# Attention, token mixing and MLP on one core: maxima of |v| at other places of VectorE's order, zero fills ahead of everything, casts of the constants behind the first sums, GpSimd's first product free of the constants

## Chip, cores and metric

One core of a Trainium2 chip runs the whole program. The metric is the device time of one execution in microseconds (us). The profile is that of one execution; the runs shown are three others of the same kernel.

## The reference, cut to what matters

Three parts follow one another. The first is a delta-rule attention over 4 batches, 8 heads, 768 positions and 48 values per head; its result, as 4 x 768 x 384, goes through a mixing of tokens and channels with sines and cosines, and then through an MLP with a normalisation.

```python
k_n = k / (norm(k) + 1e-6)
for t in range(S):
    y[t] = q[t] @ state
    state = state + beta[t] * outer(k_n[t], v[t] - k_n[t] @ state)
x = y
theta = x @ w_theta
y = w_tok_r @ (x * cos(theta)) + w_tok_i @ (x * sin(theta))
u = x + y
x = u + relu(u @ w_ch)
out = x + relu(normalised(x) * g @ w_ch1) @ w_ch2
```

The change touches only the first twentieth of the first part.

## The kernel before, in words

The attention is cut into 24 chunks of 128 tokens (4 batches of 6), each with its 8 heads side by side. For every chunk the kernel inverts a 128x128 triangular matrix per head in six levels, on TensorE, with results taken out of PSUM by VectorE and ScalarE, and then carries a state from chunk to chunk. v is scaled before it is used by one number, the largest |v| over the whole input, so that 16-bit products keep their accuracy.

The order of the work is written out by hand. One loop over `g` from -6 (`FIRST`) to 22 runs on each engine (L1205 on VectorE, L1820 on GpSimd, L835 on TensorE, L1531 on ScalarE, L516 on SyncE), and each engine has a list of operations, `emit(g)`, in which `do(op, g + a)` does `op` for chunk `g + a` if that chunk exists. So at g = -6 only the earliest operations of chunk 0 run, at g = -5 a few more, and the full list from g = 0 on. Engines meet through semaphores alone, and each engine works strictly in the order of its list. A function `before(g)` adds work ahead of a step's list.

The names and lines of the prediction's steps:

- `load_kq` (L477, L478) loads k and q of a chunk into one of three buffers `kq`; `load_v_batch` (L496 to L501) loads all of v of a batch into one of two halves of `vall`, and for batches 2 and 3 waits until the maximum of batch 0 or 1 has been taken. `const` (L492) is a table of masks with the unit matrix, loaded third.
- GpSimd, `squares` (L1722): the product k*k of a chunk into `ksq`; `k_scale` and `q_scale` (L1727, L1732): small steps on the norms; `scaled` (L1747): k and q times their factors; `natural_lo` (L1754); `beta_masks` (L1738), which reads `const`; `tt1_pairs` and `tt1` (L1782, L1788), first steps of the inverse; `a_lo` (L1775).
- VectorE, `sums` (L1049), `largest_q` (L1053), `norm` (L1061), `stack_q` (L1067), `masked` (L1077 for u = 0 and 1, L1080 for u = 2 and 3), `z_evict` (L1088), `t_evict` (L1095). `zero_pads` (L1134) and the other zero fills (L1183 to L1186) clear gaps once. `part_max(b)` (L1138) is the maximum of |v| over batch b, 128 x 2304 values. At g = -1 the four maxima are joined (L1195), spread over the partitions with two small matmuls of TensorE (`largest_v`, L794 and L796), and turned into factors (L1199 to L1202).
- TensorE, `gram` (L646, L647), `transposes` and `transpose_q` (L623, L630), `t1_transpose` (L656), `level_z` (L673), `level_t` (L694), `level_tt` (L706, L708).
- ScalarE, `square_root` (L1420), `a_hi` (L1444, shown by its helper's line 1415), `stack`, `t1` and `tt_evict` (also L1415).

In VectorE's list of one step the places that matter stand in this order:

```python
do(masked, g + 3, 3)
do(z_evict, g + 2, 3)
solve(residual_of, g + 1)
do(t_evict, g + 2, 3)
do(z_evict, g + 3, 0)
```

Of the kernel before, what the change touches and what calls it, by code (L numbers as in the profile page):

```python
# [22 lines left out]
ALU = mybir.AluOpType  # L23
# [24 lines left out]
def delta_mix_mlp(nc, k_in, q_in, v_in, beta_in, w_theta_in, w_tok_r_in, w_tok_i_in, w_ch_in, g_in,  # L48
# [21 lines left out]
    with ctx:  # L70
        def sem(name):
            return ctx.enter_context(nc.semaphore(name))
# [13 lines left out]
        def sba(name, shape, dt):  # L86
            bytes_a.append(math.prod(shape[1:]) * (2 if dt == F16 else 4))
            return stage_a.enter_context(nc.sbuf_tensor(name, shape, dt))
# [9 lines left out]
        ident = const[:, 0:P]  # L98
        upper = const[:, P:2 * P]
        tt1_mask = const[:, 2 * P:3 * P]  # L100
# [25 lines left out]
        ident4096 = sba("ident4096", [P, P], F16)  # L126
# [10 lines left out]
        nat = [sba(f"nat{i}", [P, H, NAT], F16) for i in range(NCH - 2)]  # L137
# [8 lines left out]
        s_lo = sba("s_lo", [P, HD], F16)  # L146
# [3 lines left out]
        ident16 = sba("ident16", [P, P], F16)  # L150
        tt1_mask16 = sba("tt1_mask16", [P, P], F16)
# [4 lines left out]
        one_row = sba("one_row", [1, P], F32)  # L156
        end_a("ut_parts")

        zt = [sba(f"zt{i}", [P, H, P], F16) for i in range(LEVELS)]
# [99 lines left out]
        const_ld = sem("const_ld")  # L259
# [6 lines left out]
        consts16 = sem("consts16")  # L266
        pads = sem("pads")
# [123 lines left out]
        def second_half(tile, i):  # L391
            m = 2 << i
            return tile[:, :, :].rearrange("p h (k two j) -> p h k two j", two=2, j=m)[:, :, :, 1, :]
# [8 lines left out]
        FIRST, LAST = -6, STEPS - 1  # L402
# [18 lines left out]
        def do(op, n, *args):  # L421
            if 0 <= n < STEPS:
                op(n // NCH, n % NCH, *args)

        def solve(op, n, *args):

            if n < LAST:
                do(op, n, *args)
# [42 lines left out]
        def _(sp):  # L471
            def load_kq(n):

                i = n % RING
                if n >= RING:
                    sp.wait_ge(knq_ok, n - RING + 1)
                sp.dma_start(kq[i][:, 0, :], k_in[n]).then_inc(kq_in[i], 16)  # L477
                sp.dma_start(kq[i][:, 1, :], q_in[n]).then_inc(kq_in[i], 16)  # L478

            def load_v(n):  # L480
                if n >= RING:
                    sp.wait_ge(vs_ok, n - RING + 1)
                sp.dma_start(vraw[n % RING][:, :], v_in[n]).then_inc(v_ld[n % RING], 16)

            def store_y(n):
                sp.wait_ge(y_ok, n + 1)
                sp.dma_start(x_dram[n], y_t[n % 2][:, :]).then_inc(y_st[n % 2], 16)
# [8 lines left out]
            def load_v_batch(b):  # L496

                if b >= 2:
                    sp.wait_ge(vmax_own, b - 1)
                sp.dma_start(vall[:, b % 2, :, :],  # L500
                             v_in[b * NCH:(b + 1) * NCH].rearrange("n p d -> p n d")).then_inc(vall_ld[b], 16)  # L501
# [6 lines left out]
            def stage_b1_inputs():  # L508
                sp.wait_ge(vmax_own, B)
                for i in range(2):  # L510
                    sp.wait_ge(y_st[i], 16 * NCH // 2)
                sp.dma_start(xt[:, :, 0:HD], w_theta_in.rearrange("(s p) t -> p s t", p=P)).then_inc(wraw_ld[3], 16)
                sp.dma_start(xt[:, :, HD:2 * HD], w_ch_in.rearrange("(s p) t -> p s t", p=P)).then_inc(wraw_ld[3], 16)
                sp.dma_start(xn[:, :, :], x_dram[0:NCH].rearrange("n p d -> p n d")).then_inc(xn_ld, 16)

            for g in range(FIRST, LAST):  # L516
                if g == LAST - 3:
                    stage_b1_inputs()
                if g == -2:
                    for b in range(2, B):  # L520
                        load_v_batch(b)
                n = g + 5 + RING
                if RING <= n < STEPS:
                    load_kq(n)
                n = g + 2 + RING
                if RING <= n < STEPS:
                    load_v(n)
                if g >= 0:
                    store_y(g + 0)
# [511 lines left out]
        def _(dve):  # L1041
            v = nc.vector
# [88 lines left out]
            def zero_pads(x):  # L1131

                gaps = x[:, :, :].rearrange("p h (five w) -> p (h five) w", five=5)[:, :, D:P // 2]
                v.memset(gaps, 0.0).then_inc(pads, 1)  # L1134

            def part_max(b):
                dve.wait_ge(vall_ld[b], 16)
                v.tensor_reduce(vmaxes[:, b:b + 1], vall[:, b % 2, :, :].rearrange("p n d -> p (n d)"),  # L1138
                                AX.X, ALU.max, apply_absolute_value=True).then_inc(vmax_own, 1)
# [7 lines left out]
            def emit(g):  # L1147
                solve(state_sum, g)
                do(masked, g + 3, 0)
                do(masked, g + 3, 1)  # L1150
                do(norm, g + 5)
                do(z_evict, g + 1, 5)
                do(t_evict, g + 2, 1)
                solve(right_side, g + 1)
                do(z_evict, g + 2, 2)
                do(masked, g + 3, 2)
                do(t_evict, g + 2, 2)
                do(masked, g + 3, 3)
                do(z_evict, g + 2, 3)
                solve(residual_of, g + 1)  # L1160
                do(t_evict, g + 2, 3)
                do(z_evict, g + 3, 0)
                solve(solution, g + 1)
                do(z_evict, g + 2, 4)
                do(t_evict, g + 3, 0)
                do(sums, g + 6)
                do(stack_q, g + 4)
                do(z_evict, g + 3, 1)
                do(largest_q, g + 6)

            dve.wait_ge(const_ld, 16)
            v.tensor_copy(ident16[:, :], ident).then_inc(consts16, 1)
            v.tensor_scalar(ident4096[:, :], ident, 4096.0, None, ALU.mult).then_inc(consts16, 1)
            v.tensor_copy(tt1_mask16[:, :], tt1_mask).then_inc(consts16, 1)
            zero_pads(nat[0])
            dve.wait_ge(consts16, 3)

            def before(g):

                if g == -4:  # L1180
                    for x in nat[1:]:
                        zero_pads(x)
                    v.memset(s_lo[:, :], 0.0).then_inc(pads, 1)  # L1183
                    v.memset(one_row[:, :], 1.0).then_inc(pads, 1)
                    for lv, x in enumerate(zt):
                        v.memset(second_half(x, lv), 0.0).then_inc(pads, 1)  # L1186
                if g == -3:
                    dve.wait_ge(pads, ZEROS)
                    for b in range(2):
                        part_max(b)  # L1190
                if g == -1:
                    for b in range(2, B):
                        part_max(b)
                    dve.wait_ge(vmax_own, B)
                    v.tensor_reduce(vmax[:, 0:1], vmaxes[:, 0:B], AX.X, ALU.max).then_inc(vmax_own, 1)  # L1195
                    dve.wait_ge(vmax_tr, 1)
                    v.tensor_reduce(vmax[0:1, 5:6], bank_y[0:1, 0:P], AX.X, ALU.max).then_inc(vmax_top, 1)
                    dve.wait_ge(vmax_all, 1)
                    v.tensor_scalar(vmax[:, 4:5], bank_y[:, P:P + 1], TINY, 1.0 / VS, ALU.max, ALU.mult).then_inc(vscale, 1)  # L1199
                    dve.wait_ge(vscale, 1)  # L1200
                    v.reciprocal(vmax[:, 3:4], vmax[:, 4:5]).then_inc(vscale, 1)
                    v.tensor_scalar(vmax[:, 2:3], bank_y[:, P:P + 1], TINY, 2.0**-10, ALU.max, ALU.mult).then_inc(vscale, 1)  # L1202
                    dve.wait_ge(vscale, 3)
# [510 lines left out]
        def _(pool):  # L1714
# [42 lines left out]
            def scaled_v(b, c):  # L1757
                wait(pool, v_ld[c % RING], b, 16 * (NCH // RING), 16 * (c // RING + 1))
                if b == 0 and c == 0:
                    pool.wait_ge(vscale, 3)  # L1760
                wait(pool, r_ok, b, NCH, c)
                g_.tensor_tensor(vs_t[:, :], vraw[c % RING][:, :], vmax[:, 3:4].to_broadcast([P, HD]), ALU.mult)\
                    .then_inc(vs_ok, 1)
# [46 lines left out]
            def before(g):  # L1810

                if g == -4:
                    pool.wait_ge(pads, 1)
                if g == -3:
                    pool.wait_ge(pads, ZEROS)
                if g == -1:
                    scaled_v(0, 0)

            pool.wait_ge(const_ld, 16)
            for g in range(FIRST, LAST):  # L1820
                before(g)
                emit(g)
# [175 lines left out]
```

## Time and profile before

| what | value |
|---|---|
| median of three runs | 981.73 us |
| the three runs | 976.75, 981.73, 981.86 us |
| the profiled execution | 981.3 us |
| its span in the trace | 979.5 us |
| busy: TensorE, VectorE, GpSimd, ScalarE | 91%, 62%, 51%, 49% |
| mean granted TensorE clock | 0.983 of full speed |

The span runs from the first to the last recorded instruction; the 1.8 us between it and the execution's time lie around it. All starts in the rows are microseconds from the span's start. A row of the timeline has start, duration, engine, line, operation, what is written and read, and, in brackets, how long the engine stood idle before it and what ended that. The busy share of an engine is an average over all stages; the change lies in the first 60 us.

### The profile page before, as it was taken

The page shows a single profiled execution, that of the slowest core. Times are in us where ns is not written, and L with a number is a line of the kernel's source. Part 1 is how long each engine was busy: PE and PEld are TensorE (multiplying, and loading weights), DVE is VectorE, ACT ScalarE, POOL GpSimd, SP SyncE. Part 2 cuts the span into 40 slices and gives each one's busy share as a digit, 9 for nine tenths or more (in the row PEclk, how much of TensorE's full clock was granted, in tenths as well). Part 3 has the DMA queues.
Part 4 walks back from the last instruction along what each step waited for, and adds up shares of the span by engine and source line. Part 5 has one row for each costly group of instructions (what it writes and reads, how often), then busy time and mean ns, then how long its engine had stood idle before and what let it go on. Part 6 is the DMA issues. An engine that isn't in the chain of part 4 may idle for free.

```text
span 979.5 us, 26179 instructions
## 1 busy us (share of the span) xinstructions
PE 894.9 (91%) x10579; PEld 852.8 (87%) x10579; DVE 603.2 (62%) x941; ACT 478.7 (49%) x841; POOL 504.0 (51%) x460
## 2 busy tenths in 40 slices
PE   1679999999999987799898897989999999999998
PEld 1569988998998976799798897989999999999998
DVE  5679999899999875986719449256342333433421
ACT  2558888888988864643314224144232232222220
POOL 4859999999999852654525226141312222213110
PEclk9979999999999998799999999999999999999999
DMA  7311222122211031230200200242101001011000
GB/s 221 116 49 35 68 67 66 37 68 68 67 49 53 30 107 66 84 118 1 72 26 16 80 0 25 95 147 71 49 9 41 17 31 48 16 32 49 9 17 25
DMA packets 36529, 54.99 MB, mean 56 GB/s; under 512 B 6096, under 2 KB 32976, under 8 KB 36432
## 3 DMA queue, kind: packets, MB, share of 16 engines
q1 hardware_dynamic: 36432, 53.59, 17.2%
q8 instruction: 74, 1.21, 0.5%
q14 instruction: 23, 0.19, 0.1%
HBM read 39.42 MB, written 14.16 MB: 55 GB/s over the span
## 4 chain that ended last, share of the span: by engine, by line
PE 67%; DVE 14%; issue 10%; POOL 4%; ACT 3%; DMA 1%; DVEq 0%; SPq 0%; POOLq 0%; ACTq 0%
PE bank L848 11%; PE bank L850 11%; PE bank L849 11%; PE bank L788 4%; PE bank L673 3%; PE bank L708 3%; PE bank L706 3%; PE bank L694 3%; DVE r L1239 3%; PE bank L623 2%; PE bank L646 2%; PE bank L647 2%; DVE turns L1235 2%; PE bank L770 2%; DVE z L1247 1%
## 5 line engine op out<-in xcount | busy, mean ns | idle before, releaser
L1677 ACT ACTIVATE h_hi<-bank 128x384 fp32r<-128x384 f32 x96 | 47.2, 492 | 147.4 <-PE bank L850 147.2
L1364 DVE SCALAR_TENSOR_TENSOR h_lo<-bank,h_hi 128x384 fp32r<-128x384 f32 x96 | 53.3, 557 | 93.7 <-ACT h_hi L1677 93.6
L1088 DVE TENSOR_TENSOR zt<-bank,const 128x512 f16<-128x512 f32 x144 | 98.2, 682 | 17.6 <-PE bank L673 13.6
L848 PE MATMUL bank<-xn_hi,w_hi 128*128 128x384 f32 x288 | 96.3, 335 | 4.2 <-issue 2.6
L848 PE MATMUL bank<-wtok,z 128*128 128x384 f32 x288 | 97.0, 337 | 2.0 <-DVE z L1247 1.4
L1415 ACT ACTIVATE trit<-bank 128x512 f16<-128x512 f32 x144 | 85.4, 593 | 25.0 <-PE bank L708 22.6
L848 PE MATMUL bank<-h_hi,w_hi 128*128 128x384 f32 x288 | 96.3, 334 | 0.0
L850 PE MATMUL bank<-h_hi,w_lo 128*128 128x384 f32 x288 | 96.3, 334 | 0.0
L849 PE MATMUL bank<-wtok,z 128*128 128x384 f32 x288 | 96.3, 334 | 0.0
L850 PE MATMUL bank<-wtok,z 128*128 128x384 f32 x288 | 96.2, 334 | 0.0
L849 PE MATMUL bank<-h_lo,w_hi 128*128 128x384 f32 x288 | 96.2, 334 | 0.0
L850 PE MATMUL bank<-xn_hi,w_lo 128*128 128x384 f32 x288 | 96.2, 334 | 0.0
L849 PE MATMUL bank<-xn_lo,w_hi 128*128 128x384 f32 x288 | 96.2, 334 | 0.0
L1840 POOL TENSOR_TENSOR zf<-sincos,xn 128x768 f32<-128x768 f32 x24 | 45.6, 1901 | 62.4 <-ACT sincos L1563 62.4
L1372 DVE TENSOR_TENSOR o_t<-bank,x 128x384 f32<-128x384 f32 x24 | 13.4, 557 | 96.1 <-PE bank L850 96.1
L1095 DVE TENSOR_TENSOR tri<-bank,tri 128x512 f16<-128x512 f32 x96 | 65.5, 682 | 9.9 <-PE bank L694 9.8
L708 PEld LDWEIGHTS bank<-trit,zt 128*128 128x128 f16 x1152 | 54.1, 98 | 18.4 <-issue 1.4
L1846 POOL TENSOR_TENSOR ut_lo<-ut,ut_hi 128x384 fp32r<-128x384 f32 x24 | 25.4, 1064 | 69.7 <-ACT ut_hi L1415 69.7
L1256 DVE TENSOR_TENSOR ut<-bank,xt 128x384 f32<-128x384 f32 x24 | 13.4, 557 | 77.0 <-PE bank L850 70.9
L673 PE MATMUL bank<-tri,ahi 128*128 128x64 f16 x1152 | 58.5, 194 | 2.4 <-DVE tri L1095 1.4
L706 PE MATMUL bank<-trit,ident 128*128 128x512 f16 x144 | 56.0, 389 | 2.8 <-DVE zt L1088 2.8
L848 PEld LDWEIGHTS bank<-xn_hi,w_hi 128*128 128x128 f32 x288 | 54.1, 188 | 4.8 <-issue 4.8
(175 smaller groups left out, 2737.6 us busy)
## 6 DMA issues: line engine op xcount, KB each, us to landing
kq<-k_tokens SPq DMA_DIRECT2D x24, 192.0 KB, 2.6
kq<-q_tokens SPq DMA_DIRECT2D x24, 192.0 KB, 3.6
vall<-v_tokens SPq DMA_DIRECT2D x4, 1152.0 KB, 8.9
vraw<-v_tokens SPq DMA_DIRECT2D x24, 192.0 KB, 3.2
x_attention<-y_t SPq DMA_DIRECT2D x24, 192.0 KB, 3.0
xn<-x_attention SPq DMA_DIRECT2D x4, 1152.0 KB, 5.9
x_second<-ut SPq DMA_DIRECT2D x24, 192.0 KB, 1.9
x<-x_second SPq DMA_DIRECT2D x8, 576.0 KB, 4.2
```

Of the source, the lines that this page charges most:

```text
L673: x = mm(dst[:, h], ahi[n % W][:, h, :], src[:, h], start=(h == 0), stop=(h == H - 1))
L706: mm(dst, ident16[:, :], src, start=True, stop=False)
L708: x = mm(dst[:, h], zt[lv][:, h, :], src[:, h], start=(h == 0 and lv in TT_BY_VECTOR), stop=(h == H - 1))
L848: mm(dst, ah, bh, start=(start and k == 0), stop=False)
L849: mm(dst, ah, bl, start=False, stop=False)
L850: x = mm(dst, al, bh, start=False, stop=(stop and k == len(pairs) - 1))
L1088: v.tensor_tensor(first_half(zt[lv], lv), compact(bank_z, lv), mask, ALU.mult).then_inc(z_sb, 1)
L1095: v.tensor_tensor(t, compact(bank_t, lv), t, ALU.add).then_inc(t_sb, 1)
L1364: v.scalar_tensor_tensor(h_lo[:, f, :], banks[2 + f % 3][:, 0:TB], 0.0, h_hi[:, f, :].bitcast(F32), ALU.max, ALU.subtract).then_inc(hlo_ok, 1)
L1415: a_.activation(dst, src, ACT.Copy, scale=scale).then_inc(signal, 1)
L1677: a_.activation(h_hi[:, f, :], banks[2 + f % 3][:, 0:TB], ACT.Relu).then_inc(hhi_ok, 1)
L1840: g_.tensor_tensor(zf[s % 2][:, :, :], sincos[s % 2][:, :, :], xn[:, s, :].unsqueeze(1).to_broadcast([P, 2, HD]), ALU.mult).then_inc(zf_ok, 1)
```

## The change

Four things move. On VectorE all zero fills come before everything else, and the casts of the constants (with their wait on the load of `const`) move from the front to the beginning of step g = -5. The maxima of |v| leave the front of steps -3 and -1: batches 0 and 1 are taken in step -3 behind `masked(.., 3)`, batch 2 at the same place in step -2, and only batch 3 stays ahead of step -1. On SyncE the load of v's batch 2 is issued at the front of step -3, and that of batch 3 at the front of step -2, where both stood before. On GpSimd the wait for `const` moves from the front to step -4, so that the first products no longer stand behind it.

```diff
@@ SyncE
-                if g == -2:
-                    for b in range(2, B):
-                        load_v_batch(b)
+                if g in (-3, -2):
+                    load_v_batch(g + 5)
@@ VectorE, emit(g)
                 do(masked, g + 3, 3)
+                if g == -3:
+                    part_max(0)
+                    part_max(1)
+                if g == -2:
+                    part_max(2)
                 do(z_evict, g + 2, 3)
@@ VectorE, ahead of the loop
-            dve.wait_ge(const_ld, 16)
-            v.tensor_copy(ident16[:, :], ident).then_inc(consts16, 1)
-            v.tensor_scalar(ident4096[:, :], ident, 4096.0, None, ALU.mult).then_inc(consts16, 1)
-            v.tensor_copy(tt1_mask16[:, :], tt1_mask).then_inc(consts16, 1)
-            zero_pads(nat[0])
-            dve.wait_ge(consts16, 3)
+            for x in nat:
+                zero_pads(x)
+            v.memset(s_lo[:, :], 0.0).then_inc(pads, 1)
+            v.memset(one_row[:, :], 1.0).then_inc(pads, 1)
+            for lv, x in enumerate(zt):
+                v.memset(second_half(x, lv), 0.0).then_inc(pads, 1)
@@ VectorE, before(g)
-                if g == -4:
-                    for x in nat[1:]:
-                        zero_pads(x)
-                    v.memset(s_lo[:, :], 0.0).then_inc(pads, 1)
-                    v.memset(one_row[:, :], 1.0).then_inc(pads, 1)
-                    for lv, x in enumerate(zt):
-                        v.memset(second_half(x, lv), 0.0).then_inc(pads, 1)
+                if g == FIRST + 1:
+                    dve.wait_ge(const_ld, 16)
+                    v.tensor_copy(ident16[:, :], ident).then_inc(consts16, 1)
+                    v.tensor_scalar(ident4096[:, :], ident, 4096.0, None, ALU.mult).then_inc(consts16, 1)
+                    v.tensor_copy(tt1_mask16[:, :], tt1_mask).then_inc(consts16, 1)
+                    dve.wait_ge(consts16, 3)
                 if g == -3:
                     dve.wait_ge(pads, ZEROS)
-                    for b in range(2):
-                        part_max(b)
                 if g == -1:
-                    for b in range(2, B):
-                        part_max(b)
+                    part_max(3)
@@ GpSimd
                 if g == -4:
+                    pool.wait_ge(const_ld, 16)
                     pool.wait_ge(pads, 1)
...
-            pool.wait_ge(const_ld, 16)
             for g in range(FIRST, LAST):
```

## Rows read from the trace of the kernel before

**Rows 1.** The page's first line.
```profile
span 979.5 us, 26179 instructions
```

**Rows 2.** The chain of waits that ended last, 0 to 110 us: start, us, what.
```profile
1.78 4.96 DMA const<-masks
...
50.50 4.93 DVE vmaxes L1138 x2
```

**Rows 3.** Timeline of GpSimd, 0 to 60 us.
```profile
6.82 0.86 POOL L1722 TENSOR_TENSOR ksq<-kq 128x384 f32<-128x384 f32 x1 [6.38 <-DMA const<-masks]
...
9.19 0.82 POOL L1722 TENSOR_TENSOR ksq<-kq 128x384 f32<-128x384 f32 x1
...
20.33 0.83 POOL L1722 TENSOR_TENSOR ksq<-kq 128x384 f32<-128x384 f32 x1 [0.82 <-DMA kq<-q_tokens]
...
26.61 1.27 POOL L1782 TENSOR_TENSOR trit<-ahi,tt_mask 128x512 f16<-128x512 f16 x1 [5.12 <-ACT ahi L1415]
```

**Rows 4.** Timeline of SyncE: the issues of q's chunks 0 and 1.
```profile
1.32 0.42 SPq L478 DMA_DIRECT2D kq<-q_tokens  x1
...
2.72 0.43 SPq L478 DMA_DIRECT2D kq<-q_tokens  x1
```

**Rows 5.** DMA issues at 1.32 (chunk 0) and 2.72 (chunk 1): KB, us from issue to landing.
```profile
kq<-q_tokens SPq DMA_DIRECT2D x1, 192.0 KB, 2.5
...
kq<-q_tokens SPq DMA_DIRECT2D x1, 192.0 KB, 5.0
```

**Rows 6.** Instructions on `vall`: from issue to landing, all four loads.
```profile
DMA to landing us min/median/max: 6.1/8.9/9.8
```

**Rows 7.** Timeline of VectorE, 6 to 33 us.
```profile
6.91 0.85 DVE L1173 TENSOR_SCALAR ident<-const 128x128 f16<-128x128 f32 x1
...
7.91 0.33 DVE L1134 MEMSET nat<- 128x320 uint32 x1
...
11.52 1.69 DVE L1134 MEMSET nat<- 128x320 uint32 x5
...
13.55 1.64 DVE L1186 MEMSET zt<- 128x256 uint32 x6
...
19.67 5.00 DVE L1138 TENSOR_REDUCE vmaxes<-vall 128x1 f32<-128x2304 f32 x2
24.59 1.28 DVE L1077 TENSOR_TENSOR wk<-bank,beta_mask 128x512 f32<-128x512 f32 x2
...
27.32 0.69 DVE L1080 TENSOR_TENSOR wq<-bank,const 128x512 f32<-128x512 f32 x1 [0.16 <-PE bank L647]
32.55 0.69 DVE L1088 TENSOR_TENSOR zt<-bank,const 128x512 f16<-128x512 f32 x1 [4.53 <-PE bank L673]
```

**Rows 8.** Timeline of TensorE: last `gram` of step -3's start, first `level_t` of steps -3 and -2.
```profile
20.99 0.31 PE L647 MATMUL bank<-stk 128*128 128x128 f16 x1
...
34.02 0.63 PE L694 MATMUL bank<-zt,trit 128*128 128x64 f16 x8
...
44.64 0.40 PE L694 MATMUL bank<-zt,trit 128*128 128x64 f16 x8
```

**Rows 9.** Timeline of VectorE, 41 to 44 us.
```profile
41.98 0.68 DVE L1080 TENSOR_TENSOR wq<-bank,const 128x512 f32<-128x512 f32 x1
43.32 0.69 DVE L1088 TENSOR_TENSOR zt<-bank,const 128x512 f16<-128x512 f32 x1 [0.66 <-PE bank L673]
```

**Rows 10.** Stretches: us, busy PE, PEld, DVE, ACT, POOL (count), granted clock, DMA share, GB/s.
```profile
52.00:54.00 2.00, 0.00 (x0) 0.00 (x0) 2.00 (x2) 0.00 (x0) 0.00 (x0) 0.59 0.00 0
...
348.00:350.00 2.00, 0.90 (x16) 0.62 (x16) 0.00 (x0) 0.00 (x0) 1.22 (x1) 0.83 0.86 303
```

**Rows 11.** Timeline of VectorE: the first `masked` pair of steps -1, 0 and 1.
```profile
58.05 1.29 DVE L1077 TENSOR_TENSOR wk<-bank,beta_mask 128x512 f32<-128x512 f32 x2 [0.61 <-PE bank L647]
...
74.00 1.29 DVE L1077 TENSOR_TENSOR wk<-bank,beta_mask 128x512 f32<-128x512 f32 x2
...
87.83 1.29 DVE L1077 TENSOR_TENSOR wk<-bank,beta_mask 128x512 f32<-128x512 f32 x2
```

## Prediction

> **What bounds the kernel now.** I read the page first: it is a span of 979.5 us [rows 1] in which TensorE is the busiest engine, but an average over stages says nothing of the first 60 us, where the change lies. There I followed the chain of waits. It starts with a transfer, the constants, which hold the chain until 6.74 us (1.78 + 4.96), and later it runs through the maxima of |v|, of which the second pair stands on it with 4.93 us [rows 2]. So the reader should see three places at which the engines wait for work that isn't needed yet: the constants, the first pair of maxima (5.00 us from 19.67, [rows 7]) and the second pair. From step 0 on, the steps follow each other at 13.83 us (74.00 to 87.83, [rows 11]), whatever came before; no load from outside holds them, so what is gained ahead of step 0 should reach the end whole. The sum below is therefore one of three shifts.
>
> **First shift, the start.** GpSimd's first product began at 6.82, 6.38 us idle behind the constants [rows 3]. It needs only k and q of chunk 0: q, the later, was issued at 1.32 and took 2.5, so it is there at 3.8 [rows 4, 5]. With 0.86 us the product ends at 4.7. The zero fills now lie ahead of VectorE's first sum: 0.33 + 1.69 + 1.64 us [rows 7] and two small fills between 13.20 and 13.55, some 0.35, together 4.0 us; VectorE can start them at once, when it would otherwise wait, so they end near 4.8 and cost nothing. If the transfer of q were gone as cover, they would hold the sum for up to 4 us. The second product, of chunk 1, is next on GpSimd and needs q of chunk 1: issued at 2.72, 5.0 us, there at 7.72 [rows 4, 5]. Before, it began at 9.19 [rows 3]. Everything behind it on GpSimd (the small scales, then the product of k and q with their factors) stands in order, so the start gives 9.19 - 7.76 = 1.4 us, and not the 3 us by which the first product moves. The casts of the constants start at 6.75 on VectorE and end by about 8.1, ahead of the reciprocal that follows them (10.39 before, about 9.0 now); cover 0.9 us, cost nothing. At least 0 is gained here (the transfers decide all of it), at most 3.0 (the whole move of the first product); I take 1.4, since the landing of q is a row.
>
> **Second shift, the first pair of maxima.** TensorE's last `gram` matmul ahead of step -3's maskings ended at 21.30 (20.99 + 0.31, [rows 8]), but VectorE was in the pair until 24.6 and began to mask at 24.59 [rows 7]. With the pair behind `masked(.., 3)` the masking begins at 21.36: 3.23 us. What is late next? The chunk 3 product of GpSimd landed by its transfer at 20.33 [rows 3], and that transfer runs in a full queue, so I leave it there; its own 0.83 and a small scale behind it are done by about 21.5. `tt1_pairs` would start at 26.61 - 3.23 - 1.4 = 21.98 [rows 3]: later by 0.5, so the transfer is just covered. In the new place the pair takes 5.00 us from the end of the fourth masking, where VectorE sat idle for 4.53 us before `z_evict` at 32.55 [rows 7]. In the clock of before it ends at 27.95 + 5.0 = 32.95, so `z_evict` is 0.4 late and ends at 33.6; `level_t` started only at 34.02 [rows 8], behind TensorE's transposes. Nothing of it reaches the path. The load of v's batch 2 now stands ahead of `load_kq(5)` in SyncE's list, and waits for the first maximum, at about 25.9 in the new time. `load_kq(5)` waits for `scaled` of chunk 2 anyway, at about 29.9, and its data are wanted at step -1: no cost. The batch's load takes at most 9.8 us [rows 6], until 35.7, and is wanted at 38: no cost either, and batch 3 has longer.
>
> **Third shift, the second pair.** One of the two maxima stays ahead of step -1, one moves into step -2, so 2.5 us (half of 4.93, [rows 2]) leave the front of step -1. In step -2 it starts where the fourth masking ends, 42.6, and ends at 45.06 instead of leaving VectorE free for `z_evict` at 43.32 [rows 9]: 1.74 late. Of that 0.6 is hidden, since the result of `z_evict` was there at 44.01 and `level_t` took it at 44.64 [rows 8]. The other 1.15 runs on, for from there `level_t`, `t_evict`, the next `z_evict` and the next `level_z` follow each other with hardly a gap. So this move gives 2.5 - 1.15 = 1.3 us. Bounds: 0 (all of it comes back in step -2) and 2.5.
>
> **Sum.** 1.4 + 3.2 + 1.3 = 5.9 us of 981.3, the profiled execution's own time: **975.4 us**. That execution stands 0.4 under the median of the runs shown. The bounds of the terms together: 0 + 3.2 + 0 = 3.2 to 3.0 + 3.2 + 2.5 = 8.7.
>
> **TensorE's clock** is left out of that sum and needs a word. While the second pair of maxima ran (50.50 to 55.43, [rows 2]) TensorE waited, and the granted clock fell from 2.4 to 1.2 GHz within the stretch from 52 to 54 (0.59 in the mean, [rows 10]). Step -1, at the low clock for the most part, took 15.95 us from masking to masking (58.05 to 74.00) where the next took 13.83 with more work [rows 11]: a price of at least 2.1 us, and some 0.4 in front of it. After the change TensorE still stands idle there for the one maximum, 2.5 us, and what lies around it. The nearest row is the stretch from 348 to 350, where it was busy for 0.90 of 2 us and the clock fell too (0.83 in the mean, [rows 10]). So I let it fall again, and price its staying up as a rival.
>
> **The rivals.**
> *The clock stays at 2.4 GHz.* The idle time is about halved, which speaks for it; the row at 348 speaks against. Then 2.1 + 0.4 = 2.5 more is gained: 972.9 us. Chance 0.18.
> *The clock rises later, or code is late.* TensorE also starts at the low clock (the `gram` matmul takes 0.31 at 20.99, and `level_t` 0.63 at 34.02 against 0.40 at 44.64, [rows 8]). If the new idle places in steps -3 and -2 put that rise off by a step, the 2.1 us of a step at the low clock are paid: 977.5 us. Chance 0.14.
> *The start does not move.* If the transfers land later than in this one execution (they share the queue with the constants), the 1.4 go: 976.8 us. Chance 0.1.
> *The maxima and GpSimd hold each other up: slower.* The scaling of the unit matrix took 0.85 us at 6.91, exactly beside GpSimd's product from 6.82 to 7.68, for 128 values a partition [rows 3, 7]; so the two engines can block each other. Before, the maxima ran with GpSimd idle; now three of the four run beside `tt1`, `natural_lo` and `a_lo`, which are on the path. If each of these three made GpSimd wait for its whole length, 3 x 2.5 = 7.5 us would come back: 981.3 - 5.9 + 7.5 = 982.9 us. It decides from the point at which GpSimd loses more than 5.9 of the 7.5. Against it: the fills took the same 0.33 each with GpSimd idle or busy (0.33 alone, 1.69 for five). Chance 0.03.
> The Trainium skill's page SBUF — State Buffer, in its section on what grabs the shared ports, calls the port pair between VectorE and GpSimd an exclusive lock, and says that a reduction on this chip never contends for it; by that this rival would cost nothing. No row of before shows a long reduction beside a long product of GpSimd.
> *The rest of the program falls otherwise.* The three runs lie 5.1 us apart with nothing changed (976.75 to 981.86), so the stages behind can end up lower by about as much, 970.5 us. Chance 0.07. The forecast keeps 0.48.
>
> **How the numbers follow.** A measurement of this kernel can tell about 0.5% (4.9 us) from no change. The forecast, 5.9, is over that, but by 1.0 only; of its 0.48 I count 0.40 as faster. With the clock staying up (0.18) and the low tail (0.07) that makes 0.65. The late rise (gain 3.8) and the start that doesn't move (4.5) fall within 0.5%, as does the lock (1.6 over): 0.08 + 0.14 + 0.10 + 0.01 = 0.33. For slower by over 0.5% 0.02 is left. The range reaches from 971.0 (nearly the low tail) to 978.2 (the sum's lower bound, 3.2): outside lie the lock, most of the low tail, and a little more.
>
> **What would show it.** GpSimd's first product near 3.9 and its second at about 7.8; the first maskings near 20.0; the pair of maxima right behind the fourth masking, at about 23.4, and `z_evict` waiting for nothing there; `tt1_pairs` near 22.0; `level_t` of step -2 about 3.5 us before its 44.64 (4.6 less the 1.15); the one maximum of step -1 ending about 5.9 us before 55.4; steps of 13.83 us from then on. I am wrong if `tt1_pairs` waits for the scale behind the chunk 3 transfer, if a reduction or a product beside it is longer than its row here, if the second product isn't tied to q's landing, or if the gain at step 0 is there and gone at the end.

## The result and the profile after

The changed kernel takes 976.16 us in the median of 20 runs (971.23 to 982.12), the kernel before 981.84 us in the median of 20 (975.15 to 984.99). The ratio is 0.9946 with a 95% interval of 0.9929 to 0.9963: 5.3 us faster, between 3.6 and 7.0 (the two medians lie 5.7 apart). The forecast was 975.4 us, 5.9 us faster. The profiled execution of the changed kernel has a time of 974.67 us and a span of 972.9.

In the changed kernel VectorE's lines lie one to three lower in most of `emit`: L1076 is what L1077 was, L1087 what L1088 was, L1137 what L1138 was, L693 what L694 was. GpSimd's lines are the same. First GpSimd's timeline of the changed kernel (start, us, engine, line, operation; in brackets the idle time and what ended it):

```profile
3.91 0.83 POOL L1722 TENSOR_TENSOR ksq<-kq 128x384 f32<-128x384 f32 x1 [3.48 <-DMA kq<-q_tokens]
...
7.77 0.83 POOL L1722 TENSOR_TENSOR ksq<-kq 128x384 f32<-128x384 f32 x1 [1.86 <-DMA kq<-q_tokens]
...
20.46 0.83 POOL L1722 TENSOR_TENSOR ksq<-kq 128x384 f32<-128x384 f32 x1 [2.29 <-DMA kq<-q_tokens]
21.37 0.26 POOL L1732 TENSOR_SCALAR norms<-norms 128x8 f32<-128x8 f32 x1
22.09 1.27 POOL L1782 TENSOR_TENSOR trit<-ahi,tt_mask 128x512 f16<-128x512 f16 x1 [0.46 <-ACT ahi L1415]
23.43 1.27 POOL L1788 TENSOR_TENSOR trit<-trit,ident 128x512 f16<-128x512 f16 x1
24.66 1.64 POOL L1754 TENSOR_TENSOR nat<-knq,nat 128x768 f16<-128x768 f32 x1
26.25 2.27 POOL L1775 TENSOR_TENSOR alo<-wk,ahi 128x512 f16<-128x512 f32 x2
```

Read against [rows 3]: the first product moved by 2.9 us, the second by 1.42, and what ended its idle time is the landing of q. `tt1_pairs` moved from 26.61 to 22.09; its idle time of 0.46 is the slack that was left to the chunk 3 transfer. Then VectorE's timeline of the changed kernel, the counterpart of [rows 7, 9]:

```profile
4.80 0.52 DVE L1048 TENSOR_REDUCE ksum<-ksq 128x8 f32<-128x384 f32 x1
...
6.61 0.23 DVE L1186 CAST ident<-const 128x128 f16<-128x128 f32 x1 [0.83 <-DMA const<-masks]
...
20.05 1.29 DVE L1076 TENSOR_TENSOR wk<-bank,beta_mask 128x512 f32<-128x512 f32 x2 [1.65 <-issue]
...
23.40 5.00 DVE L1137 TENSOR_REDUCE vmaxes<-vall 128x1 f32<-128x2304 f32 x2
28.32 0.68 DVE L1087 TENSOR_TENSOR zt<-bank,const 128x512 f16<-128x512 f32 x1
...
33.16 1.29 DVE L1076 TENSOR_TENSOR wk<-bank,beta_mask 128x512 f32<-128x512 f32 x2 [0.18 <-PE bank L646]
...
38.05 2.54 DVE L1137 TENSOR_REDUCE vmaxes<-vall 128x1 f32<-128x2304 f32 x1
40.51 0.68 DVE L1087 TENSOR_TENSOR zt<-bank,const 128x512 f16<-128x512 f32 x1
...
52.22 1.29 DVE L1076 TENSOR_TENSOR wk<-bank,beta_mask 128x512 f32<-128x512 f32 x2 [0.61 <-PE bank L646]
...
67.79 1.29 DVE L1076 TENSOR_TENSOR wk<-bank,beta_mask 128x512 f32<-128x512 f32 x2
```

The maskings stand at 20.05 instead of 24.59, 52.22 instead of 58.05, 67.79 instead of 74.00; the pair of maxima still takes 5.00 us, beside GpSimd's products of 1.27, 1.64 and 2.27 us. TensorE's timeline of the changed kernel at step -2:

```profile
41.25 0.41 PE L693 MATMUL bank<-zt,trit 128*128 128x64 f16 x8 [0.97 <-DVE zt L1087]
```

This `level_t` now waits for `z_evict`, 0.97 us idle: the maximum that was put in front of it. And the granted clock, in stretches of the changed kernel (columns as in [rows 10]):

```profile
48.00:50.00 2.00, 0.17 (x1) 0.08 (x1) 1.74 (x2) 0.00 (x0) 0.00 (x0) 0.78 0.00 0
50.00:52.00 2.00, 1.63 (x13) 1.41 (x13) 0.66 (x4) 0.00 (x0) 0.25 (x1) 0.50 0.00 0
...
58.00:60.00 2.00, 2.00 (x39) 1.72 (x37) 1.29 (x2) 0.87 (x2) 2.00 (x3) 0.66 0.00 0
```

TensorE did almost nothing from 48 to 50, and the clock fell from 2.4 to 1.2 GHz in that stretch, as before; it rose again between 58 and 60.

**Four distances.** Since a transfer decides when the work starts, every execution is read by the distances between its own events: from GpSimd's second product to the first masking of step -3, and on to the maskings of steps -2, -1 and 0. All numbers are starts of timeline rows of the named kernel, or their differences, in us.

| execution | 2nd product | to step -3 | to -2 | to -1 | to 0 | from there to the span's end |
|---|---|---|---|---|---|---|
| before | 9.19 | 15.40 | 13.09 | 20.37 | 15.95 | 905.5 |
| before, again | 8.61 | 15.40 | 13.10 | 20.37 | 15.00 | 904.3 |
| changed | 7.77 | 12.28 | 13.11 | 19.06 | 15.57 | 905.1 |
| changed, again | 7.68 | 12.28 | 12.91 | 18.96 | 13.71 | 908.5 |
| GpSimd's wait back | 7.86 | 12.32 | 13.20 | 19.06 | 15.63 | 905.0 |
| VectorE's order back | 7.97 | 12.21 | 13.12 | 20.17 | 15.65 | 902.0 |
| pair back | 7.36 | 15.47 | 13.10 | 20.17 | 15.83 | 901.6 |
| third back | 6.87 | 12.28 | 13.11 | 20.39 | 15.72 | 905.5 |
| constants later | 6.47 | 12.34 | 13.47 | 19.06 | 15.68 | 907.0 |
| constants later, chunk 3 early | 6.62 | 13.40 | 13.11 | 19.05 | 15.56 | 906.9 |
| 13 long matmuls | 7.22 | 12.27 | 13.14 | 18.34 | 14.14 | 905.0 |
| 13 long matmuls, again | 8.29 | 12.28 | 12.81 | 18.33 | 14.14 | 906.7 |
| 13 short matmuls | 8.14 | 12.28 | 13.11 | 20.21 | 15.65 | 902.5 |
| long ones, constants later | 6.36 | 12.71 | 13.27 | 18.34 | 15.64 | 902.2 |

### The profile page after: what moved, and what is told of

Its sections match the earlier page's. It is cut to its first block, busy times and chain, and to the rows that moved or that the text cites. A ratio compares the mean times of both kernels' runs of the same rounds, so it can differ in the third digit from the quotient of the medians.

```text
span 972.9 us, 26177 instructions
## 1 busy us (share of the span) xinstructions
PE 894.3 (92%) x10579; PEld 852.1 (88%) x10579; DVE 602.9 (62%) x941; ACT 479.1 (49%) x841; POOL 504.3 (52%) x460
## 4 chain that ended last, share of the span: by engine, by line
PE 67%; DVE 14%; issue 11%; ACT 3%; POOL 3%; DMA 1%; DVEq 0%; SPq 0%; POOLq 0%; ACTq 0%
PE bank L847 11%; PE bank L849 11%; PE bank L848 11%; PE bank L787 4%; PE bank L672 3%; PE bank L707 3%; PE bank L705 3%; PE bank L693 3%; DVE r L1239 3%; PE bank L622 2%; PE bank L645 2%; PE bank L646 2%; DVE turns L1235 2%; PE bank L769 1%; DVE z L1247 1%
## 5 line engine op out<-in xcount | busy, mean ns | idle before, releaser
L1087 DVE TENSOR_TENSOR zt<-bank,const 128x512 f16<-128x512 f32 x144 | 98.2, 682 | 11.6 <-PE bank L672 7.7
```

The source lines that it names most:

```text
L1087: v.tensor_tensor(first_half(zt[lv], lv), compact(bank_z, lv), mask, ALU.mult).then_inc(z_sb, 1)
```

## The experiments

**GpSimd's wait for the constants put back at the front.**

```diff
                 if g == -4:
-                    pool.wait_ge(const_ld, 16)
                     pool.wait_ge(pads, 1)
...
+            pool.wait_ge(const_ld, 16)
             for g in range(FIRST, LAST):
```

> The changed kernel with GpSimd's wait for the constants back at the front; VectorE's new order stays. Landmark: the first masking of step -1, at 52.22 us in the changed kernel. Theory (the start is one chain through GpSimd's first product, its sum and the second product; both edits are needed): the first product starts at 6.8, the second at about 9.2 instead of 7.77, and the landmark moves by +1.4 to 53.6. Rival (each of the two edits gives its own part of the 1.4): the landmark moves by about +0.7. Rival (the second product is tied to q's landing whatever stands ahead of it): it stays at 7.8 and the landmark at 52.2.

Measured: first product at 5.90, second at 7.86, landmark 52.44; one execution, 974.9 us. The expectation of 53.6 missed. The timeline of GpSimd of this kernel:

```profile
5.90 0.82 POOL L1722 TENSOR_TENSOR ksq<-kq 128x384 f32<-128x384 f32 x1 [5.46 <-DMA const<-masks]
7.86 0.87 POOL L1722 TENSOR_TENSOR ksq<-kq 128x384 f32<-128x384 f32 x1
```

The constants landed here at 5.83 (1.78 + 4.05 in the chain of waits), not at 6.74. The second product starts 1.96 us after the first, with no wait for a DMA in front of it. That it comes out near the changed kernel's 7.77 is luck, for q of chunk 1, issued at 2.72, landed early too:

```profile
kq<-q_tokens SPq DMA_DIRECT2D x1, 192.0 KB, 4.2
```

It was there at 6.9, and the second product started 0.9 us later. In the changed kernel q is there at 7.7 and the product follows at once, at 7.77. So the wait cost about 0.9 us, and the early landing hid most of it from the landmark. Of the three expectations the first rival, a part of its own of some 0.7, is the nearest.

**VectorE's old order put back: casts behind the constants first, zero fills at step -4.**

```diff
-            for x in nat:
-                zero_pads(x)
...
+            dve.wait_ge(const_ld, 16)
+            v.tensor_copy(ident16[:, :], ident).then_inc(consts16, 1)
+            v.tensor_scalar(ident4096[:, :], ident, 4096.0, None, ALU.mult).then_inc(consts16, 1)
+            v.tensor_copy(tt1_mask16[:, :], tt1_mask).then_inc(consts16, 1)
+            zero_pads(nat[0])
+            dve.wait_ge(consts16, 3)
...
-                if g == FIRST + 1:
...
+                if g == -4:
+                    for x in nat[1:]:
+                        zero_pads(x)
...
```

> The changed kernel with VectorE's old order: casts first behind the wait for the constants, zero fills at step -4; GpSimd's wait stays late. Theory (one chain): GpSimd's first product starts at 3.9, but its sum waits on VectorE until about 7.5 to 8.2, the second product starts at 8.8 to 9.2, and the landmark moves by +1.1 to +1.4, to 53.3 to 53.6, although only one of the two edits is undone. Rival (parts add up): +0.7. Rival (VectorE's order does nothing): 52.2.

Measured: first product at 3.74, second at 7.97 with no idle time before it on its engine, landmark 53.47; 972.9 us. The landmark is in the stated range, but not for the stated reason: the distances show the start nearly unchanged (7.97) and 1.1 us more between steps -2 and -1 (20.17 against 19.06), where in this execution the clock was low. Its stretch from 40 to 42 us has a mean granted clock of 0.62, those from 42 to 46 have 0.50. And the start stands at nearly the same time only because both transfers landed early again, the constants at 6.2 and q of chunk 1 at 7.2 (2.72 + 4.5). VectorE began the sum at 6.93, with the product done since 4.57, and the second product stands 1.79 us behind the cast at 6.18.

The distance from the cast to the second product takes the luck of the landings out. In the changed kernel it is 1.16 us (6.61 to 7.77), and 1.10 to 1.17 in the seven executions with that kernel's front and issue order: the two landings move together. In both profiles of the kernel before it is 2.42 (6.77 to 9.19, 6.19 to 8.61). With VectorE's wait alone it is 1.79, and with GpSimd's alone the second product stands 2.03 us behind the landing itself (5.83 to 7.86). So at equal landings both edits together bring 1.25 to 1.32 us, and each alone only about half of that or less: 0.6 the one on GpSimd, 0.4 the one on VectorE. The rival that parts add up holds in the main (0.7 lost here and 0.9 in the run before, not 1.4 each). Why the distance is longer with both waits than with one stands in the last section.

**The kernel before, profiled once more** (no edit).

> The kernel before, profiled once more. Theory (its second product hangs on the landing of the constants, 2.0 to 2.4 us behind it, where the changed kernel's hangs on the landing of q of chunk 1): the constants land between 5.7 and 6.8, the second product starts between 8.0 and 9.2, and so the start's share of the gain is 0.3 to 1.4 us from execution to execution, with 15.4 us from the second product to the first masking. Rival (the start's share is fixed): the second product is at 9.2 again.

Measured: constants landed at 6.16, second product at 8.61, 15.40 to the first masking; 978.64 us. The changed kernel's second product was at 6.87, 7.22, 7.36, 7.68, 7.77, 8.14 and 8.29 in the seven executions that have its front and issue order, 7.62 in the mean. So the start's share is about 1.3 us (8.9 - 7.6). A pair of executions shows anything from 0.3 to 2.3, but that spread is the landings', not the share's: measured from the cast of the constants the share is 1.25 to 1.32 in every pair, and here too q of chunk 1 had been there since 7.2 (2.72 + 4.5), 1.4 us ahead of the product.

**The first pair of maxima put back ahead of step -3.**

```diff
-                if g == -3:
-                    part_max(0)
-                    part_max(1)
...
                 if g == -3:
                     dve.wait_ge(pads, ZEROS)
+                    part_max(0)
+                    part_max(1)
```

> The changed kernel with the first two maxima back ahead of step -3. Theory: the first masking moves from 20.05 to about 23.3 and the landmark by +3.2 to 55.4; the total is 3.2 us over the changed kernel, so 0.25% under the kernel before. Rival (the pair only moves its wait, since z_evict now stands behind it): +2.0 or less. Rival (more comes back, since the chunk 3 transfer then has slack): +3.6 or more.

Measured: 15.47 us from the second product to the first masking against 12.28, that is 3.19, and 0.9974 of the kernel before (0.9951 to 0.9996), 2.5 us under it; 976.05 us in the median of 12 runs. The landmark is at 56.10: 3.19 from the pair, less 0.4 for an early q, plus 1.1 between steps -2 and -1. That 1.1 is the clock. The stretches of this kernel:

```profile
42.00:44.00 2.00, 0.61 (x8) 0.46 (x8) 1.96 (x2) 1.27 (x2) 2.00 (x3) 0.83 0.03 8
44.00:46.00 2.00, 1.98 (x28) 1.71 (x29) 0.75 (x2) 0.59 (x2) 2.00 (x3) 0.50 0.00 0
```

TensorE was busy for 0.61 of the 2 us from 42 to 44, beside the third maximum, and its clock fell there: the same idle place that exists in the changed kernel. Neither rival on the pair holds: the whole 3.2 us counts.

**The third maximum put back ahead of step -1.**

```diff
-                if g == -2:
-                    part_max(2)
...
                 if g == -1:
+                    part_max(2)
                     part_max(3)
```

> The changed kernel with the third maximum back ahead of step -1. Theory (2.5 us leave step -1's front, 1.2 of them come back in step -2): level_t of step -2 starts 1.15 us earlier, at 40.1 instead of 41.25, and the landmark moves by +1.3 to 53.5. Rival (the whole 2.5 counts): 54.7. Rival (nothing is gained by it): 52.2.

Measured: 20.39 us between the maskings of steps -2 and -1, against 19.06: 1.33. TensorE's `level_t` of this kernel:

```profile
39.23 0.40 PE L693 MATMUL bank<-zt,trit 128*128 128x64 f16 x8
```

It stands 6.97 us behind its step's masking (32.26), in the changed kernel 8.09 (41.25 - 33.16): 1.12 come back in step -2. The landmark, 52.65, is 0.9 earlier than forecast, all of it the landing of q (second product at 6.87). The total of the one execution was 975.72 us.

**The constants' load behind chunk 1.**

```diff
-            sp.dma_start(const[:, :], const_in).then_inc(const_ld, 16)
-            for n in range(1, RING):
-                load_kq(n)
+            load_kq(1)
+            sp.dma_start(const[:, :], const_in).then_inc(const_ld, 16)
+            load_kq(2)
```

> The changed kernel with the load of the constants issued behind k and q of chunk 1. Theory (the second product waits for q of chunk 1, and the transfer of q of chunk 3, a full queue's, is the next bound 0.5 us behind): the second product starts at 6.6 to 6.9 instead of 7.77, but GpSimd's product of chunk 3 stays at 20.4, and the landmark gains only 0.3 to 0.5, to 51.7 to 51.9. Rival (no bound at chunk 3's transfer): the whole 1.0 is gained, 51.2. Rival (the casts of the constants become the bound): 52.2 or later.

Measured: second product at 6.47, product of chunk 3 at 19.78, landmark 51.34; 975.85 us. GpSimd's timeline of this kernel:

```profile
19.78 0.83 POOL L1722 TENSOR_TENSOR ksq<-kq 128x384 f32<-128x384 f32 x1 [2.86 <-DMA kq<-q_tokens]
...
21.02 1.27 POOL L1782 TENSOR_TENSOR trit<-ahi,tt_mask 128x512 f16<-128x512 f16 x1
```

The second product was earlier than expected, but not tied to q of chunk 1, which was there at 6.1: q of chunk 0 landed late (first product at 4.51), and the second follows the first by 1.96 us, as in the first experiment. `tt1_pairs` follows the chunk 3 work with no idle time: that transfer is now the bound, as expected. From the second product to step -1 it is 44.87 us (51.34 - 6.47), in the changed kernel 44.45: 0.4 is held back. The size was off (0.9 gained, not 0.3 to 0.5), since chunk 3 landed 0.7 us earlier in this execution than in the other.

**The same, and chunk 3 ahead of v's batch 1.** Only `load_v_batch(0)` stays at the front; `load_v_batch(1)` and the three `load_v` follow `load_kq(3)`.

```diff
-            for b in range(2):
-                load_v_batch(b)
-            for n in range(RING):
-                load_v(n)
+            load_v_batch(0)
...
                 if RING <= n < STEPS:
                     load_kq(n)
+                if n == RING:
+                    load_v_batch(1)
+                    for i in range(RING):
+                        load_v(i)
```

> As the run before, and the loads of v's batch 1 and of the three chunks of v are issued behind k and q of chunk 3. Theory: chunk 3 lands at about 15 to 16, its product no longer waits, and the whole 1.0 us arrives: landmark at 51.2. Rival (the bound in step -3 is another one): it stays at 51.7 to 51.9. Rival (v's batch 1 is now late for its maximum): over 52.2.

Measured: second product at 6.62, product of chunk 3 at 18.10 without a wait for a DMA, landmark 52.18; 976.4 us. The theory missed: chunk 3 is no bound any more, but nothing is gained. VectorE's timeline of this kernel shows why:

```profile
8.48 0.23 DVE L1187 CAST ident<-const 128x128 f16<-128x128 f32 x1 [2.59 <-DMA const<-masks]
```

The constants landed only at 8.46, and the reciprocal behind the casts came at 9.01 (7.80 in the run before). The distance to the first masking grew by 1.1 us. This rival stood in the expectation of the run before, not in this one's. The new order can't have made the constants late: both kernels issue the same loads up to v's batch 0 at 4.62, and the run before issues its next one, batch 1, only at 8.53, behind this landing. So it is the spread between executions (7.1 in the run before), and this run doesn't tell what the new order is worth with the constants there in time.

**13 matmuls of 512 columns while TensorE waits for the last maximum.** They write a PSUM bank that nothing reads before it is written anew: work that nothing uses.

```diff
                 if g == -1:
+                    for i in range(13):
+                        mm(bank_r[1][:, :], ident16[:, :], stk[0][:, 0, 0:4, :].rearrange("p h t -> p (h t)"), start=True, stop=True)
                     largest_v()
```

> The changed kernel with 13 matmuls of 512 columns that nothing reads, while TensorE waits for the last maximum (some 2.8 us of work in 3.0 us of idle time). Theory (the low clock of step -1 costs 2.1 us or more): the granted clock stays at 2.4 GHz through steps -2 to 0, step -1 takes 13.2 to 13.8 us from masking to masking instead of 15.57, and step 0's first masking comes at 65.2 to 66.0 instead of 67.79. Rival (step -1 is bound by VectorE and GpSimd, not by the clock): it stays at 15.0 or more.

Measured: 0.9885 of the kernel before (0.9857 to 0.9913), 969.11 us in the median of 6 runs. Step 0's masking comes at 65.11; steps -1 and 0 are 14.14 us apart instead of 15.57, and step -1 itself starts 0.7 earlier (18.34 against 19.06). The stretches of this kernel:

```profile
48.00:50.00 2.00, 1.44 (x8) 0.43 (x5) 1.49 (x3) 0.00 (x0) 0.00 (x0) 1.00 0.00 0
50.00:52.00 2.00, 1.81 (x35) 1.54 (x35) 1.41 (x5) 0.31 (x1) 1.08 (x3) 1.00 0.03 8
```

The clock stays at 2.4 GHz. From the second product to step 0 it takes 57.89 us against 60.02: the low clock cost 2.1 us in the changed kernel's first profile. But the time fell by more than that, so the changed kernel, this one and two more were run side by side.

**The changed kernel again** (no edit).

> The changed kernel once more, as the partner of the next three runs on the same chip. Both theories: step 0's first masking 60.0 us behind GpSimd's second product, as in the first profile; total about 0.54% under the kernel before, in its interval of 0.37 to 0.71%. Theory (the landing of q of chunk 1 differs between executions by up to 0.9 us): the second product starts anywhere from 6.9 to 7.8 and everything up to step -1 keeps its distance from it.

Measured: 0.9955 (0.9933 to 0.9977), 975.75 us in the median of 12 runs; the result repeats. The second product is at 7.68, but from there to step 0 it takes 57.86 us and not 60.0: in this execution the clock was low for a short while only. Its stretches:

```profile
50.00:52.00 2.00, 1.82 (x19) 1.80 (x20) 0.68 (x5) 0.00 (x0) 0.64 (x1) 0.50 0.00 0
52.00:54.00 2.00, 1.44 (x21) 1.00 (x17) 1.47 (x4) 1.45 (x3) 1.59 (x5) 0.66 0.36 97
54.00:56.00 2.00, 1.50 (x29) 1.30 (x30) 1.81 (x4) 1.52 (x4) 1.92 (x2) 1.00 0.03 9
```

So the same kernel pays 2.1 us for the low clock in one execution and hardly anything in another.

**The 13 long matmuls again** (same edit).

> The kernel with 13 matmuls of 512 columns once more, beside the changed kernel on the same chip. Theory (clock alone): 2.1 to 2.7 us under the changed kernel, some 0.25%. Rival (clock, and a pause of TensorE late in the attention, at a place fixed in its code, that 13 more matmuls move away): 4 to 6 us under it, some 0.5%; the pause of 2.2 us ahead of the 16 matmuls of the last steps is then 0.3 or absent.

Measured: 0.9942 (0.9920 to 0.9963), 974.33 us in the median of 9 runs. This interval does not meet that of the same kernel in the first series (0.9857 to 0.9913), and can't be told from the changed kernel beside it. The 57.56 us from the second product to step 0 are there; the total is not. Between series the ratio of one kernel can thus move by 0.5%, and the 11 us of the first are not to be counted on.

**13 short matmuls**, 16 columns each at the same place.

```diff
                 if g == -1:
+                    for i in range(13):
+                        mm(bank_r[1][:, 0:16], ident16[:, :], stk[0][:, 0, 0, 0:16], start=True, stop=True)
                     largest_v()
```

> The same 13 matmuls at the same place with 16 columns each in place of 512: as many instructions, hardly any work. Theory (the clock needs the work): the granted clock falls in step -1 as in the changed kernel, step -1 takes 15.6 us. Rival theory of the pause's place in the code: the pause of 2.2 us late in the attention is gone here too, so the total is about 2 us under the changed kernel though the clock falls; without that rival the total is that of the changed kernel.

Measured: 0.9931 (0.9908 to 0.9955), 972.95 us in the median of 6 runs; step -1 takes 15.65 us, the length expected. But the clock did not fall where it was expected to:

```profile
50.00:52.00 2.00, 0.00 (x0) 0.00 (x0) 1.97 (x2) 0.00 (x0) 0.00 (x0) 1.00 0.00 0
...
58.00:60.00 2.00, 2.00 (x31) 2.00 (x29) 1.38 (x3) 0.49 (x2) 2.00 (x2) 0.50 0.01 4
```

It had been low in step -2 (0.69, 0.50, 0.50 and 0.60 from 40 to 48), stayed at 1.00 over the wait for the last maximum, and fell only behind step -1's masking at 53.74, as it did in the run with VectorE's order put back, which has no added matmuls. So this run doesn't show whether matmuls of 16 columns would keep the clock up over that wait. The rival on the pause holds for its place; for the total it is open, as the interval overlaps the changed kernel's. The list of waits from 330 to 362 us (who waited, for what, us in total, times, longest) has this row in the changed kernel's first profile, a wait for nothing that the profile shows:

```profile
PE bank L769 <- issue: 2.2, 1, 2.2
```

With the short matmuls the longest such row of TensorE in the same list is another instruction's:

```profile
PE bank L672 <- issue: 0.3, 1, 0.3
```

In all ten executions with TensorE's old code the pause stands in the same group of 16 matmuls (L769 or L770), behind its second, with 0.4 to 2.4 us. With 13 more matmuls ahead of it, the longest pause is at other instructions, with 0.3 to 1.0. The count tells more. A stretch from the span's start to just before the pause's end gives, for the changed kernel and for the kernel of the next run:

```profile
0.00:343.40 343.40, 310.15 (x6759) 281.77 (x6760) 296.46 (x515) 278.76 (x486) 309.67 (x300) 0.99 0.25 77
...
0.00:339.70 339.70, 310.43 (x6759) 280.84 (x6760) 296.04 (x515) 278.65 (x486) 308.40 (x300) 0.99 0.25 76
```

The pause stands behind TensorE's matmul number 6759 in all ten, and with 13 more matmuls there is one behind number 6759 again in three of the four executions (0.2, 0.2 and 1.0 us), although that is now 13 matmuls earlier in the work.

**The long matmuls and the constants' load behind chunk 1** (both edits above).

> The 13 long matmuls and the constants' load behind chunk 1. Theory: 0.3 to 1.0 us less than with the matmuls alone; too little for the timing, but step 0's first masking comes at 64.1 to 64.8 instead of 65.1. Rival (the later constants hold the casts up, as in the run with chunk 3's loads moved): 65.1 or later.

Measured: 0.9926 (0.9898 to 0.9954), 971.26 us in the median of 7 runs: the lowest median of the joint series, but its interval overlaps the changed kernel's (0.9933 to 0.9977), so no version is shown to beat the change. Step 0's masking came at 66.32. That is in the rival's range, but mostly for another reason: the clock, up until step -1's masking at 50.68, fell for a while behind it, and the step took 15.64 us. The rival's own cause accounts for 0.4 us: the reciprocal follows the casts at once (8.06), and step -3 comes 12.71 us behind the second product instead of 12.28. The filler keeps the clock over the wait, not over the idle places behind it.

## Why the prediction was right, point by point

**The sum** was 1.4 + 3.2 + 1.3 = 5.9 us. The first profile has step -1 5.83 us earlier, and the measured time is 5.3 us lower (3.6 to 7.0).

**First shift, 1.4 forecast.** 1.42 in the pair of profiles, about 1.3 over all executions. Right in its bound: the second product waits for the landing of q of chunk 1. What the working didn't have is how far a landing moves from one execution to the next: 6.87 to 8.29 for the second product with the same issue order, and 5.7 to 7.2 for the casts that follow the constants' landing. A single row of a landing was taken as a price, with a range of its own of about 0.7 us either way. It did no harm, since the kernel before hangs on the constants and the changed one on q of chunk 1, and the second landing followed the first by the same time in every execution (1.10 to 1.17 us from cast to product): the difference of the two rows was safe where neither row was. That the first pair of profiles had nearly equal landings (casts from 6.77 and 6.61) is luck for the 1.42, not for the 1.3. And "the casts end by about 8.1" was 7.1, since it took their 0.85 us for the instruction's own length.

**Second shift, 3.2 forecast.** 3.12 in the pair of profiles (15.40 to 12.28), 3.19 in the experiment. What hides the pair in its new place held too: `level_t` of step -3 comes 9.45 us behind its masking (29.50), before 9.43 (34.02 - 24.59). The transfer of chunk 3 was covered by 0.46 us, forecast 0.5.

**Third shift, 1.3 forecast.** 1.31 in the profiles (20.37 to 19.06), 1.33 in the experiment; of the 2.5 us, 1.12 come back, forecast 1.15.

**The clock.** The forecast let it fall again, and it fell, in both profiles of the changed kernel. What it costs was forecast at 2.5; it is 2.1 in the first profile and near nothing in the second. The rival "the clock rises later" did not come: in all fourteen executions the second `level_t` of step -3 takes 0.40 or 0.41 us, the length at the high clock. What came instead is a fall of its own. In three of the experiments' executions the clock rose in time and fell again in step -2, for 1.1 us each, not 2.1. The third maximum opened an idle place there (0.97 us in the row of `level_t`). In neither of the two profiles of the changed kernel did it happen.

**The lock.** The rival on the slower side, that reductions and GpSimd hold each other up, is refuted by the rows after: 5.00 for the pair and 2.54 for the single one, 1.27, 1.64 and 2.27 for GpSimd's work, as before.

**What lies behind step 0** was taken as fixed. It is not: 901.6 to 908.5 us in the fourteen executions, in kernels whose work behind step 0 is the same. The 0.4 us by which the first profile gained more than 6.2 is inside that. The 5.3 us measured can therefore not be split into the three shifts; the distances can. One slip without weight: the sum's lower bound of 3.2 gives 978.1 as the end of the range, not 978.2.

## What to carry to other kernels

Work that an engine does "at the front, since it needs nothing" costs its full length if others wait for that engine's next result; move it behind the last result that others need, up to the idle time that stands there (5.00 us of maxima went into 4.53 us, with 0.8 us of slack behind). Where the idle time is shorter than the work, only the overhang less the slack comes back, and it opens an idle place on the engine that waits. If two engines wait for the same load at the front, undo both waits (one alone brought half of the gain here, or less), and price the gain by the distance between the two landings that bind before and after: the landings moved by 1.4 us between executions, their distance by less than 0.1. A part worth 1 to 3 us in 980 is measured by distances between events of its own stage, not by the total.

## What the runs showed of the hardware that was not expected

**A cast can be held by a product on another engine.** The cast or scaling of a 128x128 constant takes 0.22 us. In the kernel before it took 0.85 beside GpSimd's product, in both profiles [rows 3, 7]. The run with GpSimd's wait at the front shows it again at another instruction. VectorE's timeline of that kernel, beside GpSimd's product from 7.86 to 8.73:

```profile
7.83 0.21 DVE L1187 TENSOR_SCALAR ident<-const 128x128 f16<-128x128 f32 x1
7.96 0.84 DVE L1188 CAST tt_mask<-const 128x128 f16<-128x128 f32 x1
```

The 0.63 us by which 0.85 exceeds 0.22 is also what lies between the kernel before and the run with VectorE's order put back, where the casts run with GpSimd idle and take 0.22: with both waits, product and casts start together, the scaling is held, and the sum behind it is late (2.42 us from cast to second product, against 1.79). The zero fills and the long reductions beside GpSimd kept their lengths.
The Trainium skill's page SBUF — State Buffer (section Who interferes with whom) says that copies, casts and tensor-scalar operations can take the port pair shared with GpSimd, as an exclusive lock for a whole instruction, and that reductions on this chip can't; the rows agree with both, 0.85 and 0.84 against 0.22, and 5.00 unchanged.

**A pause at a fixed place of TensorE's code.** It has 0.4 to 2.4 us in executions of the same code, beside the loads of 2.3 MB for the next stage, and stands behind matmul number 6759 with and without 13 matmuls added far ahead of it. The trace has a transfer that fits. The stretch from 341.0 to 341.1 us of the changed kernel's first profile shows one start on a queue of the kind instruction (packets, MB, share):

```profile
q8 instruction: 1, 0.02, 63.7%
```

The pause ends at 343.49, 2.5 us behind that start. In all ten executions with TensorE's old code such a transfer starts 2.4 to 3.1 us ahead of the pause's end, whether the pause is 0.4 or 2.4 us long. So the engine most likely waits for code. That it is late because of the data loads was argued and not tried.
The Trainium skill's page Runtime: NRT & Kernel Launch says that an engine's code is fetched in blocks through a DMA queue of its own while the engine runs; a pause that goes by the count of instructions and not by time, with such a transfer ahead of its end each time, agrees with that.

**Open:** why the whole time of one kernel differed by 0.5% between two series (0.9885 and 0.9942), and which of the later idle places make the 7 us between executions behind step 0.
